# Attention and expert layer on one core: how the pooled queries are turned and split, and who takes a fifth low part

### What does this kernel compute?

```python
# q, k, v: (4, 8, 1152, 64) fp32; w_in 512x1024, w_out 1024x512
q_pool = q.reshape(B, H, S // 2, 2, D).mean(axis=3)
scores = (1 / sqrt(D)) * q_pool @ k.T
attn = exp(scores - max(scores)); attn = attn / (sum(attn) + 1e-9)
x = (attn @ v), heads side by side: 2304 tokens x 512
h = x @ w_in
solu = h * softmax(h)
ln = (solu - mean) / sqrt(var + 1e-6) * g_ln
out = ln @ w_out
```

### What does the change do?

The two neighbouring raw queries are no longer summed and split ahead of the turn. TensorE transposes each of them in fp32 and accumulates the second on the first in PSUM (18 transposes of 64 stationary columns a pair of heads, for 9 of 128). ScalarE writes the high part of the sum from PSUM, one copy a chunk for two, and VectorE subtracts it from the PSUM bank to write the low part, before the bank is used again. The high part is made in the lower 64 partitions, and a DMA doubles it to the upper ones, for the first pair too. GpSimd no longer splits queries, and takes the low part of tile 6 from VectorE; its ring of fp32 weights has four buffers for two. The places of the three chunks in the queues of TensorE and ScalarE move.

```diff
-    POOL_LO = [1, 3, 4, 7]
+    POOL_LO = [1, 3, 4, 6, 7]
     DVE_LO = [t for t in range(KT) if t not in POOL_LO]
-    DRING, PRING = 4, 2
+    DRING, PRING = 4, 4
...
 # SyncE
-                        if n.within(4, HEADS):
-                            sp.wait_ge(q_split, n.count(lambda m: m // 2 - 1))
+                            sp.wait_ge(q_turned, n.count(lambda m: NCH * (m // 2 - 1)))
...
-                if n.j % 2 == 0 and n.within(2, HEADS):
+                if n.j % 2 == 0 and n.within(0, HEADS):
                     s = n.j % UH
                     sp.wait_ge(q_placed, n.count(lambda m: NCH * (m // 2 + 1)))
-                    sp.dma_start(qT_high[0:D, s:s + 2, :].bitcast(fp32),
-                                 qT_high[D:P, s:s + 2, :].bitcast(fp32)).then_inc(q_doubled[s // 2], 16)
+                    sp.dma_start(qT_high[D:P, s:s + 2, :].bitcast(fp32),
+                                 qT_high[0:D, s:s + 2, :].bitcast(fp32)).then_inc(q_doubled[s // 2], 16)
...
 # GpSimd
-            def split_q(m):
...
             def step(n):
-                low_part(n - 1, 3)
+                low_part(n - 1, 4)
                 begin_projections(n, 1)
                 split_v(n)
                 split_k(n + 3)
                 low_part(n, 0)
                 low_part(n, 1)
-                if n.j % 2 == 1:
-                    split_q(n + 3)
                 begin_projections(n + 1, 0)
                 low_part(n, 2)
                 begin_projections(n, 2)
+                low_part(n, 3)
...
 # ScalarE, place_q
-                nc.scalar.activation(pair(qT_low, slice(0, D)), turned(slice(0, D)), ACT.Copy)
...
-                nc.scalar.activation(pair(qT_high, slice(D, P)), turned(slice(D, P)), ACT.Copy).then_inc(q_placed, 1)
+                nc.scalar.activation(of_pair(qT_high, s, cols), turned_pair(), ACT.Copy).then_inc(q_placed, 1)
...
 # ScalarE, exp_h
+                if x.j == 0 and isinstance(x.i, int):
+                    act.wait_ge(pool_low, len(POOL_LO) * HEADS)
...
 # ScalarE, step
                 exp_high(n, 1)
-                if n.j % 2 == 0:
-                    place_q(n + 2, 1)
                 begin_projections(n, 2)
                 exp_full(n, 1)
                 if n.j % 2 == 0:
-                    place_q(n + 2, 2)
+                    place_q(n + 2, 1)
                 exp_high(n, 2)
                 exp_full(n, 2)
                 exp_high(n, 3)
+                if n.j % 2 == 0:
+                    place_q(n + 2, 2)
                 exp_full(n, 3)
...
 # VectorE
-            dve.wait_ge(q_loaded[0], 16)
...
+            def low_q(m, c):
+                if not m.within(0, HEADS):
+                    return
+                cols = slice(c * CH * HALF, (c + 1) * CH * HALF)
+                s = m.j % UH
+                dve.wait_ge(q_placed, m.count(lambda h: NCH * (h // 2) + c + 1))
+                nc.vector.tensor_tensor(of_pair(qT_low, s, cols), turned_pair(),
+                                        of_pair(qT_high, s, cols).bitcast(fp32), ALU.subtract).then_inc(q_low_done, 1)
...
             def step(n):
...
                 reduce_scores(n + 1, 7)
+                if n.j % 2 == 0:
+                    low_q(n + 2, 0)
                 reduce_scores(n + 1, 8)
                 reduce_scores(n + 1, 9)
                 reduce_scores(n + 1, 10)
                 row_vmax(n + 1)
+                if n.j % 2 == 0:
+                    low_q(n + 2, 1)
                 reduce_scores(n + 1, 11)
                 low_part(n, 0)
                 reduce_scores(n + 1, 12)
+                if n.j % 2 == 0:
+                    low_q(n + 2, 2)
...
                 reduce_scores(n + 2, 1)
+                reduce_scores(n + 2, 2)
                 low_part(n, 5)
-                reduce_scores(n + 2, 2)
                 reduce_scores(n + 2, 3)
                 begin_projections(n, 2)
-                low_part(n, 6)
...
 # TensorE, turn_q
-                if c > 0 and not first_pair(m):
-                    pe.wait_ge(q_placed, m.count(lambda h: NCH * (h // 2) + c))
-                bank = queries_bank(m, c)
+                if c > 0:
+                    pe.wait_ge(q_low_done, m.count(lambda h: NCH * (h // 2) + c))
+                pe.sem_inc(pe_pass, 1)
                 for e in range(CH):
-                    last = nc.tensor.transpose(bank[:, e * P:(e + 1) * P].bitcast(fp32r),
-                                               q_parts[:, c * CH + e, :], ident_r[:, :])
+                    for f in range(FACTOR):
+                        last = nc.tensor.matmul(tr_ps[0:D, e * P:(e + 1) * P],
+                                                q_raw[:, m.j // 2 % 2, c * CH + e, f, :], ident[:, :],
+                                                is_transpose=True, start=(f == 0), stop=(f == FACTOR - 1))
                 last.then_inc(q_turned, 1)
...
 # TensorE, step
                 score(n, 4)
+                score(n, 5)
                 if n.j % 2 == 0:
                     turn_q(n + 2, 1)
-                score(n, 5)
-                if n.j % 2 == 0:
-                    turn_q(n + 2, 2)
                 weigh_values(n - 1, 2)
                 score(n, 6)
                 score_for_max(n + 1, 11)
                 score_for_max(n + 1, 12)
                 score(n, 7)
+                if n.j % 2 == 0:
+                    turn_q(n + 2, 2)
```

More of the change, by code:

```diff
@@ L111, in build @@
         k_parts = sb("k_parts", [P, 2, KT, 2 * D], fp32r, attn)
-        q_sum = sb("q_sum", [P, KT, D], fp32, attn)
-        q_parts = sb("q_parts", [P, KT, 2 * D], fp32r, attn)
-        FIRST_FREE = KT * D * (2 + 2 * FACTOR + 4 + 1 + 2)
+        sb("first_gap", [P, KD * DFF + 4 * DM - KT * D * (2 + 2 * FACTOR + 4)], fp32, attn)
+        p_pool = sb("p_pool", [P, PRING, SQ], fp32, attn)
+        FIRST_FREE = KD * DFF + 4 * DM + PRING * SQ
         kT_both = sb("kT_both", [P, 2, KT * P], fp32r, attn)
@@ L133, in build @@
         p_dve = sb("p_dve", [P, DRING, SQ], fp32, attn)
-        p_pool = sb("p_pool", [P, PRING, SQ], fp32, attn)
         denom = sb("denom", [P, QT], fp32, attn)
@@ L174, in build @@
         k_split = sem("k_split")
-        q_split = sem("q_split")
+        q_low_done = sem("q_low_done")
         k_rounded = sem("k_rounded")
-        q_pooled = sem("q_pooled")
-        q_rounded = sem("q_rounded")
+        pe_pass = sem("pe_pass")
         v_rounded = sem("v_rounded")
@@ L259, in tile, with of_pair, turned_pair @@
             return Turn(0, t, UT)
[L261 to L266, removed]
+        def of_pair(buffer, s, cols):
+            return buffer[0:D, s:s + 2, cols].rearrange("p h (t c) -> p h t c", c=HALF)
+        def turned_pair():
+            return tr_ps[0:D, 0:CW].rearrange("p (t h c) -> p h t c", h=2, c=HALF)
         x_view = x_all[:, :].rearrange("p (b h j d) -> p b h j d", b=B, h=H, j=QT)
@@ L506, in place_q @@
                 cols = slice(c * CH * HALF, (c + 1) * CH * HALF)
[L508 to L512, removed]
-                nc.scalar.activation(pair(qT_low, slice(0, D)), turned(slice(0, D)), ACT.Copy)
-                if first_pair(m):
-                    nc.scalar.activation(pair(qT_high, slice(0, D)), turned(slice(D, P)), ACT.Copy)
-                nc.scalar.activation(pair(qT_high, slice(D, P)), turned(slice(D, P)), ACT.Copy).then_inc(q_placed, 1)
+                nc.scalar.activation(of_pair(qT_high, s, cols), turned_pair(), ACT.Copy).then_inc(q_placed, 1)
             def scores_of(n, t):
@@ L858, in turn_k @@
                 pe.wait_ge(k_split, m.count(lambda h: h + 1))
[L859 to L862, removed]
+                if c == 0 and m.j % 2 == 0:
+                    pe.wait_ge(q_low_done, m.count(lambda h: NCH * (h // 2 + 1)))
                 elif c == 0:
@@ L875, in turn_q @@
                     return
-                pe.wait_ge(q_split, m.count(lambda h: h // 2 + 1))
+                pe.wait_ge(q_loaded[m.j // 2 % 2], m.count(lambda h: 16 * (h // 4 + 1)))
                 if c == 0 and m.within(1, HEADS):
                     pe.wait_ge(k_placed, m.count(lambda h: NCH * h))
-                if c > 0 and not first_pair(m):
-                    pe.wait_ge(q_placed, m.count(lambda h: NCH * (h // 2) + c))
-                bank = queries_bank(m, c)
+                if c > 0:
+                    pe.wait_ge(q_low_done, m.count(lambda h: NCH * (h // 2) + c))
+                pe.sem_inc(pe_pass, 1)
                 for e in range(CH):
-                    last = nc.tensor.transpose(bank[:, e * P:(e + 1) * P].bitcast(fp32r),
-                                               q_parts[:, c * CH + e, :], ident_r[:, :])
+                    for f in range(FACTOR):
+                        last = nc.tensor.matmul(tr_ps[0:D, e * P:(e + 1) * P],
+                                                q_raw[:, m.j // 2 % 2, c * CH + e, f, :], ident[:, :],
+                                                is_transpose=True, start=(f == 0), stop=(f == FACTOR - 1))
                 last.then_inc(q_turned, 1)
```

(2 more changed lines are left out.)

### What does the profiler show before the change?

One profiled execution on the slowest core, in us unless ns is written; L12 is line 12 of the kernel. 1 busy time (PEld: TensorE's weight loads), 2 busy tenths in 40 slices (PEclk: granted clock), 3 DMA queues, 4 the chain that ended last, 5 costly groups with the idle time before them and its releaser, 6 DMA issues.

```text
span 788.0 us, 21264 instructions
## 1 busy us (share of the span) xinstructions
PE 704.4 (89%) x7496; PEld 604.4 (77%) x7496; DVE 605.7 (77%) x1106; ACT 492.4 (62%) x892; POOL 433.8 (55%) x375
## 2 busy tenths in 40 slices
PE   3889898889999989999899899958899999999996
PEld 2568787877878878878788787857788888888885
DVE  5688988889889889898898998857756565655552
ACT  3388788877887888878878888754423222232321
POOL 2577978779788797797887977634010100100000
PEclk9999999999999999999999999987999999999998
DMA  4332233222432243223322322231110101001011
GB/s 150 90 106 64 77 88 108 81 60 75 113 82 75 60 105 105 60 75 92 103 75 60 101 64 47 47 108 48 62 27 15 27 13 27 21 19 27 13 27 27
DMA packets 41796, 51.68 MB, mean 66 GB/s; under 512 B 24672, under 2 KB 24672, under 8 KB 41760
## 3 DMA queue, kind: packets, MB, share of 16 engines
q1 hardware_dynamic: 41760, 51.18, 24.9%
HBM read 32.51 MB, written 4.72 MB: 47 GB/s over the span
## 4 chain that ended last, share of the span: by engine, by line
PE 58%; DVE 19%; issue 13%; DMA 4%; ACT 3%; SPq 2%; DVEq 1%; ACTq 0%; POOLq 0%; POOL 0%
PE h_ps L978 12%; PE y_ps L1099 11%; DVE chunk_max L675 9%; PE smax_ps L903 8%; PE st_ps L923 6%; PE st_ps L924 5%; DVE p_low L696 5%; PE pv_ps L946 4%; PE pv_ps L948 3%; PE pv_ps L947 3%; PE zt_ps L1079 2%; SPq L295 2%; DMA qT_low<-neg_max 1%; ACT qT_high L518 1%; PE tr_ps L883 1%
## 5 line engine op out<-in xcount | busy, mean ns | idle before, releaser
L675 DVE TENSOR_REDUCE chunk_max<-smax_ps 128x1 f32<-128x384 f32 (+1 forms) x480 | 248.1, 547 | 50.5 <-PE smax_ps L903 48.3
L531 ACT ACTIVATE p_high<-st_ps 128x576 f16<-128x576 f32 x288 | 190.8, 663 | 85.1 <-PE st_ps L924 82.0
L424 POOL TENSOR_TENSOR p_low<-p_pool,p_high 128x576 f16<-128x576 f32 x128 | 187.4, 1469 | 92.5 <-ACT p_pool L551 92.2
L903 PE MATMUL smax_ps<-kT_both,qT_high 128*128 128x384 f32 (+1 forms) x480 | 169.6, 386 | 28.6 <-DVE chunk_max L675 21.6
L923 PE MATMUL st_ps<-qT_high,kT_both 128*128 128x288 f32 x576 | 182.0, 327 | 4.9 <-DMA qT_low<-neg_max 3.6
L946 PE MATMUL pv_ps<-v_parts,p_high 128*128 128x65 f16 x1440 | 165.3, 196 | 16.5 <-DVE p_low L696 16.5
L696 DVE TENSOR_TENSOR p_low<-p_dve,p_high 128x576 f16<-128x576 f32 x160 | 173.1, 1083 | 3.6 <-ACT p_dve L551 3.6
L924 PE MATMUL st_ps<-qT_low,kT_one 128*128 128x288 f32 x576 | 164.8, 297 | 0.0
L946 PEld LDWEIGHTS pv_ps<-v_parts,p_high 128*128 128x128 f16 x1440 | 131.3, 99 | 41.8 <-DVE p_low L696 16.8
L947 PE MATMUL pv_ps<-v_parts,p_high 128*128 128x64 f16 x1440 | 162.8, 194 | 0.0
L948 PE MATMUL pv_ps<-v_parts,p_low 128*128 128x65 f16 x1440 | 161.9, 195 | 0.0
(11 more groups left out here) (84 smaller groups left out, 1153.3 us busy)
## 6 DMA issues: line engine op xcount, KB each, us to landing
k_raw<-in_k SPq DMA_DIRECT2D x32, 288.0 KB, 3.5
q_raw<-in_q SPq DMA_DIRECT2D x16, 576.0 KB, 4.0
v_raw<-in_v SPq DMA_DIRECT2D x32, 288.0 KB, 3.4
kT_one<-kT_both SPq DMA_DIRECT2D x32, 288.0 KB, 4.2
out<-y_sb SPq DMA_DIRECT2D x36, 128.0 KB, 2.3
qT_high<-qT_high SPq DMA_DIRECT2D x15, 288.0 KB, 3.1
qT_low<-neg_max SPq DMA_DIRECT2D x128, 0.5 KB, 2.0
w_in_raw<-in_w_in SPq DMA_DIRECT2D x1, 2048.0 KB, 7.8
```

Of the source, the lines that this page charges most:

```text
L424: nc.gpsimd.tensor_tensor(weights_of(p_low, r, t), p_pool[:, s, :], weights_of(p_high, r, t), ALU.subtract).then_inc(pool_low, 1)
L531: nc.scalar.activation(weights_of(p_high, r, t).rearrange("p (g c) -> p g c", g=2), scores_of(n, t), ACT.Exp, scale=SM_SCALE)
L675: nc.vector.reduce_max(chunk_max[0:rows, m.j % 2, j, c:c + 1], smax_ps[(NCH * QT * m.j + o) % 2][0:rows, 0:CW], AX.X).then_inc(smax_reduce ...
L903: nc.tensor.matmul(smax_ps[(NCH * QT * m.j + o) % 2][0:rows, 0:CW], qT_high[:, m.j % UH, j * P:j * P + rows], kT_both[:, m.j % 2, c * CW:( ...
```

### How long did it take before?

| | |
|---|---|
| device time, median of 3 | 788.64 us |
| the profiled execution: own time, span | 789.8 us, 788.0 us |
| mean granted TensorE clock | 0.987 |
| PE busy | 704.4 us (89%) |
| DVE busy | 605.7 us (77%) |
| ACT busy | 492.4 us (62%) |
| POOL busy | 433.8 us (55%) |

### Did it help?

Slower: a run takes 2.1% more time than it did.

The changed kernel takes 805.45 us (median of 4 runs, 804.14 to 810.1), the kernel before, timed beside it, 789.29 us: a ratio of 1.0213, 95% interval 1.0166 to 1.0261. That is 16 us slower, outside the forecast's range.

The account below looks back on a forecast made before the run. The prediction took the coupled TensorE and VectorE queues to bound attention; VectorE's -0.5 us, transposes' up to +1.0 and the stall's -0.7 made about -0.25 us per pair, -4 us over 16 pairs: 785 us, range 775 to 799.

Parts of the forecast that it names:

- The period of a pair follows the coupled queues of TensorE and VectorE: Attention stage: 31.8 us per pair of heads, set by TensorE and VectorE waiting for each other over two score banks.
- Two low parts of 1.11 us less on VectorE, net -0.5 us a pair: VectorE, attention: gives up two low parts of the weights, 2.2 us, for three subtractions, 1.7 us: net -0.5 us per pair.
- Three subtractions of about 0.56 us on VectorE: VectorE, attention: three 64x384 subtractions from PSUM per pair, about 0.56 us each by the nearest row, 1.7 us.
- Transposes at a spacing of about 0.1 us, up to +1.0 us a pair: TensorE, attention: 18 transposes for 9, about 0.1 us apart, up to +1.0 us per pair, less if 64 columns load faster.
- The stall between the turns of the queries goes in part, -0.7 us a pair: Query turns: stall of 7.8 + 4.0 us over 8.4 pairs; wider spacing may remove part, about -0.7 us per pair.
- The net, -0.25 us a pair and -4 us in all: Attention stage: all terms together about -0.25 us per pair, -4 us over 16 pairs.
- The strongest way to end slower: VectorE's subtraction waits behind ScalarE's copy, near 801 us: VectorE subtractions queue behind ScalarE copies and exponentials: +1.0 us per pair, near 801 us; slower by over 0.2% given 0.36.

### Why was the prediction wrong?

**The main cause.** The change makes TensorE's loop of four heads longer, from 1763 to 1805 instructions, and the loop's code is then reloaded at each of the five jumps back. TensorE stands still for about 3.1 us each time (15.3 us over five), and after four of them it is granted the lower clock level (1.2 GHz for 2.4) for 3.4 to 6.8 us. The prediction put the cost of the longer code at nothing, without a reason; this is its step that failed. With TensorE's loop written out and its work, order and waits kept, so that there is no jump back (and no register arithmetic for the counts), the changed kernel took 784.32 us in place of 805.45 us: the reload costs 21 us. The kernel before, written out the same way, took 790.65 us in place of 789.42 us, so that the arithmetic is worth nothing that shows. The kernel before, with its turn brought to 1805 instructions by semaphore increments alone, fetched 70 packets of instructions, as the changed kernel does, for 24. So the change as such gains 5 to 6 us, and the reload takes that and 16 us more.

The Trainium skill, "Runtime: NRT & Kernel Launch", section "Instruction fetch mechanics", says that TensorE's instruction memory holds 2048 instructions, that it is filled in blocks of 16 KiB, 256 instructions, and that a taken branch to a target outside the current window of two pages has to wait for a fetch. The packets of 16 KB and the pauses at the jump agree with it. The size does not: here a loop of 1763 instructions ran without a reload, 1794 (the changed kernel without its redundant waits) and 1805 had one at each jump, and 1770 at some, all under 2048; and a loop of 1763, which jumped back without a fetch, is far over the window of two pages, 512 instructions. The measurement decides.

**The period of a pair follows the coupled queues of TensorE and VectorE.** Half right. TensorE's half fits: with its loop written out it was busy 31.5 of 33 us, and each pause of about 3 us made its pair 3.5 to 5.1 us longer. VectorE's did not hold in the changed kernel: with the low part of tile 6 given back to VectorE, and 32 semaphore increments ahead of TensorE's loop, the kernel took 804.88 us, for 804.48 us with these increments alone, and a pair without a pause still took 31.3 us. So the term of -0.5 us a pair for VectorE's work had no place in the sum, as far as this test reaches.

**Two low parts of 1.11 us less on VectorE, net -0.5 us a pair.** Misread and too small. The 1.11 us is the part of an instruction of 1.83 us that lay on the chain of waits, and of another tile; the low parts of tile 6 took 0.74 and 0.90 us in the kernel before. VectorE's busy time fell by 25.9 us, 1.6 us a pair, largely because the low parts that it kept got shorter: one takes 897 ns on average, for 1083 ns before. What shortened them was not tested.

**Three subtractions of about 0.56 us on VectorE.** Right: 0.544 us each (median).

**Transposes at a spacing of about 0.1 us, up to +1.0 us a pair.** Right as to the spacing: six of them take 0.82 us from first start to last end, one alone 0.27 us, which is 0.11 us apart. The step that failed is the next one: the transposes were priced by TensorE's time alone. Nine more matmuls a pair are also 36 more instructions in each turn of the loop, and the forecast never asked what the longer code does at the jump back.

**The stall between the turns of the queries goes in part, -0.7 us a pair.** Right in kind, and more. TensorE's waits at those turns from 100 to 500 us, first two lines before the change, then one after:

```profile
PE tr_ps L883 <- ACT qT_high L518: 9.7, 13, 0.8
...
PE tr_ps L883 <- ACT kT_both L496: 2.8, 12, 0.3
```

```profile
PE tr_ps L857 <- ACT kT_both L473: 1.7, 6, 0.3
```

12.5 us became 1.7 us. That is 10.8 us over 12.6 pairs, 0.9 us a pair, against the 1.0 us of the nine transposes more.

**The net, -0.25 us a pair and -4 us in all.** Where there is no jump this came out near: 31.5 us a pair on average for 31.9 us, and 784.32 us for 790.65 us with both loops written out. That is in part luck, as the sum contained a gain on VectorE that was misread and, by the test above, does not act.

**The strongest way to end slower: VectorE's subtraction waits behind ScalarE's copy, near 801 us.** The time was close, the reason wrong. VectorE waited 2.9 us for that copy in 266 us, 0.35 us a pair in place of 1.0 us, and the written-out kernel, with the same chain in it, is faster than the kernel before.

**What stays open.** What decides, near the limit, whether a jump finds its code: at 1770 instructions (the changed kernel without its redundant waits and without 12 small products a turn) the same execution reloaded at three jumps and not at two. Moving the start of the loop by 32 instructions changed nothing at 1805, and no other shift was tried. The slowest runs at 1770, up to 817.37 us, are even slower than the changed kernel with all its five reloads. Which part of the change brings its gain of about 0.4 us a pair was not tried alone. The waits at the turns of the queries, 0.9 us a pair less, are used up by the transposes more. TensorE's wait for VectorE's row maxima is not it either: with both loops written out it was 10.9 us before and 11.6 us after, from 100 to 500 us. Four fp32 buffers for two, the moved places in the queues and the shorter low parts remain.

### What carries over to other kernels?

Before adding instructions to a long unrolled loop, count that engine's instructions in one turn, weight loads too, and look at the page's row of instruction packets: a jump in their number, with pauses called "issue" at the first work of a turn, points to a loop that no longer stays loaded. Then write the loop out, which gave the 21 us back here; shortening its turn helps only if it goes far enough (1794 was not, 1770 was so only at some jumps). Compare single periods and not only the total: a cost that comes once per loop turn, and not in every period, points at the loop and not at the work in it.

### What did the runs show of the hardware?

- A loop of TensorE with 1763 instructions a turn ran from what was loaded; with 1794 or more it fetched about nine packets of 16 KB a turn and stood still for about 3 us at every jump back; with 1770 it did so, for about 4 us, at three of five jumps in one execution, and the time of ten executions spread from 788.2 to 817.37 us.
- Straight code was not held up by its loading: with the attention loop written out the kernel fetched 57 packets in all, and the longest pause at its scores from 100 to 500 us was 0.8 us.
- After four of five pauses of about 3 us TensorE was granted 1.2 GHz for 3.4 to 6.8 us: a pause can cost more than its length.
- Semaphore increments on TensorE's queue were not free: behind groups of 21 between matmuls it stood still 12 times, up to 2.9 us each, 33.3 us in all. Ahead of the loop of the changed kernel 32 of them cost nothing that shows (804.48 us for 805.45 us).
